# Seven products for eight in the gate and value matmuls of the last two token blocks

## The diff under test

In the last two blocks a step computes [gate; value] (2 x 128 rows) for two tiles from a weight matrix A and an input B, each cut in 2 x 2: A11, A12 are the two contraction halves (256) of gate, A21, A22 those of value; B11, B21 the halves of the first tile, B12, B22 those of the second. With S1 to S4 and T1 to T4 as sums and differences of these, seven products of 6 matmuls give the four results. S1 to S4 are made on GpSimd in each step (WA, WB), T1 to T4 on VectorE once for each phase (XW in the first layer, Y in the second). P1, P6, P7 and P4 add up in one bank of PSUM; ScalarE copies the sum out after each of the first three (p1, u2, u3). P2 has a bank of its own; P5 and then P3 share one. The result: gate of tile 1 is P1 + P2, of tile 2 P1 + P6 + P5 + P3, value of tile 2 P1 + P6 + P7 + P5, of tile 1 P1 + P6 + P7 + P4. Products of step j + 1 stand between those of step j. The two value buffers of weights move to the memory of the first stage, and a fourth raw weight buffer is added for the second.

```diff
+
+
+    PRODUCTS = {"P1": ("A11", "B11"), "P2": ("A12", "B21"), "P3": ("S4", "B22"), "P4": ("A22", "T4"),
+                "P5": ("S1", "T1"), "P6": ("S2", "T2"), "P7": ("S3", "T3")}
+    A_PLACE = {x: n for n, x in enumerate(("A11", "A12", "S1", "A22", "S2", "S3", "S4"))}
+    B_PLACE = {x: n for n, x in enumerate(("B11", "B21", "B22", "T1", "T2", "T3", "T4"))}
+
+    HALF_ROWS = ((0, 0), (0, 1), (1, 0), (1, 1), (1, 2), (1, 3), (0, 2), (0, 3))
+
+    SPLITS = (("B11", "B22", "T1", "T2", "B21", "T3", "T4"), ("B11", "T1", "T2", "B21", "T3", "T4", "B22"))
+    MADE = (("T1", "T3", "T2", "T4"), ("T1", "T2", "T3", "T4"))
...
+    def step_order(ph):
+
+        last = ph == PHASES - 1
+        for x in ("P1", "P5", "Y4", "P6", "Y5", "P2", "Y6"):
+            if x[0] == "P":
+                yield x, ph, 0, 0
+            elif phases[ph][1]:
+                yield "Y", ph, int(x[1]), 0
+            else:
+                yield "XW", phases[ph][0], int(x[1]), 0
+        if ph == STAGE1 * MLPS:
+            yield "WB", ph, 1, 0
+        for j in range(FT):
+            more = j + 1 < FT
+            if more:
+                yield "P1", ph, j + 1, 0
+            yield "E1", ph, j, 0
+            yield "P7", ph, j, 0
+            if j:
+                yield "E2", ph, j - 1, 0
+                yield "P5", ph, j, 0
+            yield "C2", ph, j, 0
+            if j + 2 < FT or not last:
+                yield ("WA",) + next_step(ph, j + 2) + (0,)
+            if more:
+                yield "P6", ph, j + 1, 0
+            if j and (more or not last):
+                yield ("WB",) + next_step(ph, j + 1) + (0,)
+            if j in (5, 6):
+                yield "WO", ph, j - 5, 0
+                yield "US", ph, j - 5, 0
+            yield "P4", ph, j, 0
+            if more:
+                yield "P2", ph, j + 1, 0
+            yield "P3", ph, j, 0
+        yield "E2", ph, FT - 1, 0
...
+            gate2, val2 = u2_gate2_val2[:, W:2 * W], u2_gate2_val2[:, 2 * W:3 * W]
+
+            out_sb2 = [u2_gate2_val2[:, n * DM:(n + 1) * DM] for n in range(2)]
+            u3 = sb(two, "u3", [P, W])
+            gate1 = sb(two, "gate1", [P, W])
+            u_sp2 = [sb(two, f"u_sp2_{i}", [P, 2, 2 * W], F32R) for i in range(U_RING)]
             u_raw2 = sb(two, "u_raw2", [P, FT, 2 * W])
-            u_sp2 = [sb(two, f"u_sp2_{i}", [P, 2, 2 * W], F32R) for i in range(U_RING)]
-            out_sb2 = [sb(two, f"out_sb2_{i}", [P, DM]) for i in range(2)]
         u_flat = u_raw1[:, :, :].rearrange("p f w -> p (f w)")
...
         out_sb1 = [u_flat[:, n * DM:(n + 1) * DM] for n in range(2)]
@@ -335,11 +454,8 @@
...
-            return raw[raw_use[kind, n - n % 2] % RAW_RING][:, n % 2, :, :].rearrange("p t f -> p (t f)")
...
+        def x_block(t, name):
+
+            h, c = {"B11": (0, 0), "B12": (1, 0), "B22": (1, 2), "B21": (0, 2), "T1": (0, 0), "T3": (1, 0), "T2": (1, 2), "T4": (0, 2)}[name]
+            c0 = (BLOCK_FIRST[t] + h) * W
+            col, step = (0, c0) if c0 < XCOLS < c0 + W else (c0 % XCOLS, W // 2)
+            base = x_t[:, c, col:col + W // 2]
+            return bass.AP(base.tensor, base.offset, [base.ap[0], [XCOLS, 2], [step, 2], [1, W // 2]])
...
+        def a_blocks(n, part, first, last):
+            x = a_sp[n % GV_RING][:, part, A_PLACE[first]:A_PLACE[last] + 1, :, :]
+            return x.rearrange("p b t f -> p (b t f)")
...
+        def wa_blocks(n):
+
+            return (raw_pair(n, 0), "A11", "A12"), (s2[:, :, :].rearrange("p t f -> p (t f)"), "S2", "S2")
+
+        def wb_blocks(n):
+            return (s34[n % 2][:, :, :, :].rearrange("p b t f -> p (b t f)"), "S3", "S4"), (raw_pair(n, 1), "S1", "A22")
...
+                elif kind == "WA":
+                    n = step2(a, b)
+                    s3, s4 = (s34[n % 2][:, x, :, :].rearrange("p t f -> p (t f)") for x in range(2))
+                    s2_flat = s2[:, :, :].rearrange("p t f -> p (t f)")
+                    k = raw_use["gv", a * FT + b]
+                    pool.wait_ge(raw_loaded[raw_places[k]], raw_count[k] * 32)
+                    if n == 0:
+                        pool.wait_ge(ring_done, RINGS)
+                    else:
+                        pool.wait_ge(wa_lo_done, 2 * n)
+                    if n >= 2:
+                        pool.wait_ge(wb_lo_done, 2 * (n - 2) + 1)
+                    apart(pool)
+                    nc.gpsimd.tensor_tensor(s3, raw_block(n, "A11"), raw_block(n, "A21"), ALU.subtract).then_inc(s_made, 1)
+                    pool.wait_ge(s_made, 4 * n + 1)
+                    apart(pool)
+                    nc.gpsimd.tensor_tensor(raw_block(n, "A21"), raw_block(n, "A21"), raw_block(n, "A22"), ALU.add).then_inc(s_made, 1)
+                    pool.wait_ge(s_made, 4 * n + 2)
+                    nc.gpsimd.tensor_tensor(s2_flat, raw_block(n, "A21"), raw_block(n, "A11"), ALU.subtract).then_inc(s_made, 1)
+                    pool.wait_ge(s_made, 4 * n + 3)
+                    nc.gpsimd.tensor_tensor(s4, raw_block(n, "A12"), s2_flat, ALU.subtract).then_inc(s_made, 1)
+                elif kind == "WB":
+                    n = step2(a, b)
+                    for x, (src, first, last) in enumerate(wb_blocks(n)):
+                        pool.wait_ge(wb_hi_done, 2 * n + x + 1)
+                        apart(pool)
+                        nc.gpsimd.tensor_tensor(a_blocks(n, LO, first, last), src, a_blocks(n, HI, first, last).bitcast(FP32),
+                                                ALU.subtract).then_inc(wb_lo_done, 1)
...
+            def make_t(ph, name):
+                first, second = {"T1": ("B12", "B11"), "T3": ("B22", "B12"), "T2": ("B22", "T1"), "T4": ("B21", "T2")}[name]
...
+                nc.vector.tensor_tensor(x_block(t, name), x, y, ALU.subtract).then_inc(t_made, 1)
...
+                elif kind == "XW":
+                    ph = a * MLPS
+                    if b == 0:
+                        dve.wait_ge(xn_done, rms0[a] * KT + 2 * KT)
+                    if b == 1:
+                        split_lo(ph, "B11")
+                        make_t(ph, "T1")
+                    elif b == 2:
+                        split_lo(ph, "B22")
+                        make_t(ph, "T3")
+                        make_t(ph, "T2")
+                    elif b == 3:
+                        split_lo(ph, "T1")
+                    elif b == 4:
+                        split_lo(ph, "T2")
+                        split_lo(ph, "B21")
+                        make_t(ph, "T4")
+                    elif b == 5:
+                        split_lo(ph, "T3")
+                    elif b == 6:
+                        split_lo(ph, "T4")
...
+                elif kind == "Y":
+                    if b == 0:
+                        split_lo(a, "B11")
+                    elif b == 1:
+                        make_t(a, "T1")
+                    elif b == 2:
+                        make_t(a, "T2")
+                        split_lo(a, "T1")
+                    elif b == 3:
+                        split_lo(a, "T2")
+                        split_lo(a, "B21")
+                        make_t(a, "T3")
+                    elif b == 4:
+                        make_t(a, "T4")
+                        split_lo(a, "T3")
+                    elif b == 6:
+                        split_lo(a, "T4")
+                        split_lo(a, "B22")
...
+                elif kind == "WA":
+                    n = step2(a, b)
+                    for x, (src, first, last) in enumerate(wa_blocks(n)):
+                        dve.wait_ge(wa_hi_done, 2 * n + x + 1)
+                        nc.vector.tensor_tensor(a_blocks(n, LO, first, last), src, a_blocks(n, HI, first, last).bitcast(FP32),
+                                                ALU.subtract).then_inc(wa_lo_done, 1)
+                elif kind == "P2":
+                    n = step2(a, b)
+                    dve.wait_ge(p1_taken, n + 1)
+                    dve.wait_ge(p_ready["P2"], n + 1)
+                    if n:
+                        dve.wait_ge(si1_done, n)
+                    apart(dve)
+                    nc.vector.tensor_tensor(gate1[:, :], psum[:, product_bank(kind, a, b), 0:W], p1[:, :], ALU.add
+                                            ).then_inc(gate1_done, 1)
+                elif kind == "C2":
+                    n = step2(a, b)
+                    dve.wait_ge(u3_taken, n + 1)
+                    dve.wait_ge(p_ready["P5"], n + 1)
+                    if n:
+                        dve.wait_ge(u2_done, n)
+                    rows_gone(a, b, dve)
+                    apart(dve)
+                    nc.vector.tensor_tensor(val2, psum[:, product_bank("P5", a, b), 0:W], u3[:, :], ALU.add
...
+                elif kind in PRODUCTS:
+                    n, bank = step2(a, b), product_bank(kind, a, b)
+                    a_name, b_name = PRODUCTS[kind]
+                    if kind == "P1":
+                        pe.wait_ge(wa_lo_done, 2 * n + 1)
```

(74 more changed lines are left out.)

361 lines of the change are left out of this document (322 added, 39 removed).

## What the kernel has to compute

```python
# attention: causal softmax(q kT / 8 + bias of cumulated s) v, for B=4, H=8, S=576, D=64
x = attention.transpose(0, 2, 1, 3).reshape(2304, 512)
# first gated layer, on rows with RMS norm
xn = x / sqrt(mean(x * x) + 1e-6) * rms_g
g = xn @ w_gate                   # 512 -> 1536
x = (g * sigmoid(g) * (xn @ w_val)) @ w_out      # 1536 -> 512
# second gated layer, other weights, no norm
g = x @ w2_gate
out = (g * sigmoid(g) * (x @ w2_val)) @ w2_out
```

## Where the time went without the edit

| what | value |
| --- | --- |
| time, median of 3 runs | 1182.82 us (1182.48 to 1183.6) |
| time of the profiled execution | 1181.2 us |
| its span in the trace | 1179.4 us |
| TensorE busy | 1117.9 us, 95% |
| VectorE busy | 590.8 us, 50% |
| ScalarE busy | 529.7 us, 45% |
| GpSimd busy | 540.5 us, 46% |
| granted TensorE clock, mean | 0.987 of full |

### Profiler output for the unedited kernel

The page is one execution under the profiler, slowest core; times in us unless marked ns, Lnnn a source line. Parts: engine busy times, 40 slices in busy tenths (PEclk is TensorE's granted clock), DMA queues, the critical chain, the costliest instruction groups (busy, mean ns, idle before and its releaser), DMA issues.

```text
span 1179.4 us, 18475 instructions
## 1 busy us (share of the span) xinstructions
PE 1117.9 (95%) x6468; PEld 1036.1 (88%) x6468; DVE 590.8 (50%) x1260; ACT 529.7 (45%) x1105; POOL 540.5 (46%) x534
## 2 busy tenths in 40 slices
PE   5867999998899999997899999999999999999998
PEld 4656999997789889985799999999789999999986
DVE  6887557647666876666322433224632243322332
ACT  5765555555566666664322333223442233322323
POOL 3664667657567776674332332233223243232321
PEclk9986999999999999999999999999999999999999
DMA  7532554444444544422312221222131221112211
GB/s 178 148 91 77 137 147 139 115 126 120 137 129 128 158 120 120 116 73 72 99 54 72 72 64 45 71 60 84 54 107 56 70 85 59 52 56 72 72 36 54
DMA packets 184059, 109.88 MB, mean 93 GB/s; under 512 B 64865, under 2 KB 163169, under 8 KB 183969
## 3 DMA queue, kind: packets, MB, share of 16 engines
q1 hardware_dynamic: 181536, 108.12, 32.1%
q10 hardware_dynamic: 2432, 0.59, 0.2%
HBM read 103.88 MB, written 4.79 MB: 92 GB/s over the span
## 4 chain that ended last, share of the span: by engine, by line
PE 52%; DVE 2%; issue 1%; ACT 1%; DMA 0%; POOL 0%; SPq 0%; ACTq 0%; POOLq 0%
PE psum L1074 34%; PE psum L965 17%; DVE u_sp L735 1%; DMA out<-out_sb 0%; DVE xs L807 0%; ACT wo_sp L852 0%; PE psum L1057 0%; PE psum L1042 0%; DVE sq_sum L792 0%; DVE x_t L802 0%; ACT u_sp L859 0%; ACT out_sb L951 0%; POOL probs L684 0%; POOL wo_sp L650 0%; PE psum L1022 0%
## 5 line engine op out<-in xcount | busy, mean ns | idle before, releaser
L1074 PE MATMUL psum<-xs,gv_sp 128*128 128x384 f32 x3456 | 636.8, 340 | 0.0
L1074 PEld LDWEIGHTS psum<-xs,gv_sp 128*128 128x128 f32 x3456 | 592.6, 188 | 8.2 <-issue 4.6
L643 POOL TENSOR_TENSOR gv_sp<-raw,gv_sp 128x1024 fp32r<-128x1024 f32 x96 | 230.2, 2398 | 359.4 <-ACT gv_sp L845 358.4
L650 POOL TENSOR_TENSOR wo_sp<-raw,wo_sp 128x512 fp32r<-128x512 f32 x96 | 130.4, 1360 | 168.1 <-ACT wo_sp L852 168.1
L735 DVE TENSOR_TENSOR u_sp<-u_raw,u_sp 128x384 fp32r<-128x384 f32 (+1 forms) x96 | 131.9, 1375 | 120.3 <-ACT u_sp L859 119.9
L936 ACT ACTIVATE th<-psum 128x384 f32<-128x384 f32 x144 | 70.7, 491 | 237.9 <-PE psum L1074 237.3
L814 DVE SCALAR_TENSOR_TENSOR th<-th,psum 128x384 f32<-128x384 f32 x144 | 79.3, 551 | 187.9 <-ACT th L936 187.6
L965 PE MATMUL psum<-wo_sp,u_sp 128*128 128x512 f32 x648 | 158.3, 402 | 14.0 <-DVE u_sp L735 12.9
L965 PEld LDWEIGHTS psum<-wo_sp,u_sp 128*128 128x128 f32 x648 | 121.7, 190 | 47.6 <-DVE u_sp L735 17.4
L965 PE MATMUL psum<-u_sp,wo_sp 128*128 128x384 f32 x864 | 159.0, 340 | 1.1 <-POOL wo_sp L650 0.8
L965 PEld LDWEIGHTS psum<-u_sp,wo_sp 128*128 128x128 f32 x864 | 148.2, 188 | 3.5 <-issue 2.6
(11 more groups left out here) (73 smaller groups left out, 777.0 us busy)
## 6 DMA issues: line engine op xcount, KB each, us to landing
raw<-in_moe_w_gate SPq DMA_DIRECT2D x96, 256.0 KB, 3.0
raw<-in_moe_w_val SPq DMA_DIRECT2D x96, 256.0 KB, 3.4
raw<-in_moe_w_out SPq DMA_DIRECT2D x96, 256.0 KB, 2.9
cum_bc<-cum_scratch SPq DMA_DIRECT2D x32, 288.0 KB, 4.5
cum_tail<-cum_scratch SPq DMA_DIRECT2D x32, 144.0 KB, 3.8
v_raw<-in_v SPq DMA_DIRECT2D x32, 128.0 KB, 2.4
q_raw<-in_q SPq DMA_DIRECT2D x30, 128.0 KB, 2.5
k_raw<-in_k SPq DMA_DIRECT2D x30, 128.0 KB, 2.5
```

The source lines that it names most:

```text
L643: nc.gpsimd.tensor_tensor(gv_sp[n % GV_RING][:, LO, :, :, :].rearrange(flat), raw_tiles("gv", n), gv_sp[n % GV_RING][:, HI, :, :, :].rearr ...
L650: nc.gpsimd.tensor_tensor(wo_sp[n % WO_RING][:, LO, :], raw_tiles("wo", n), wo_sp[n % WO_RING][:, HI, :].bitcast(FP32), ALU.subtract).then ...
L1074: mm = nc.tensor.matmul(psum[:, bank, 0:W], w_sp[:, w, int(g), kt, :], x_sp[:, x, kt, c * W:(c + 1) * W], start=kt == 0 and (w, x) == PASS ...
```

## Forecast, written ahead of the run

The prediction took TensorE as the limit in the last two blocks' gate and value products: 1182.8 us less 49.7 for removed matmuls, plus 20 given back in waits, makes 1153 us, with a range of 1139 to 1168.

## On the chip

The edit saved 1.5% of the run time.

The changed kernel took 1164.39 us, the median of 4 runs (1162.97 to 1165.53), against 1182.65 us for the kernel before (1180.23 to 1183.6): 18.3 us less, a ratio of 0.9848 with a 95% interval of 0.9828 to 0.9868. Its profiled execution has a span of 1160.9 us.

What follows compares the result with a forecast made beforehand.

Steps and rivals of the forecast that it cites:

- this term: Gate and value products of the last two blocks: 288 matmuls leave TensorE's path, 49.7 us saved.
- 20 us given back: Whole kernel: 4 us in split steps, 8 and 3 at starts from down sums, 5 before the second stage.
- the entry of the second stage: Before the second stage TensorE already waits 9.2 us on VectorE's splits; the added ones cost some 5 us more.
- The two steps of each phase that also split u and the output weights: Gate and value phases: only these steps wait, half a microsecond each, 4 us in all.
- the work of each engine in a step: Gate and value step: ScalarE 4.7 us, VectorE 5.6 to 6.2, GpSimd about 5.5; all fit in 7.25.
- The rival that the prediction named: VectorE and GpSimd slow each other, steps exceed 8.5 us, 60 us given back, near 1195 us; chance of slower 0.06.
- three starts: Phase starts from the down sums: VectorE's splits and differences cost 4 us at each of two, 3 at the last block.

## Afterwards

### Why the prediction was right in direction and 11 us too low

The main cause of the measured outcome is TensorE's own time: 288 matmuls of 173 ns left the stage in which nothing else set the end, 49.9 us. With those matmuls put back as a repeated product and all else left changed, the kernel took 1202.7 us against 1164.4: 38.3 us of the 49.7 show there, and the rest fills waits. The prediction had this term as 49.7 us, and it holds. It forecast 20 us given back, for 1153 us; measured were 31.5 us in the traces, for 1164.4 us, inside the range of 1139 to 1168. Of these, 23.9 were lost in the four gate and value parts, 6.0 at the entry of the second stage, and 1.6 lie ahead of it.

**The two steps of each phase that also split u and the output weights: 4 us forecast, 13 measured.** This is the step that failed. Each such pair lost 3.2 us in three of the phases and 3.6 in the first. The forecast had added the work of each engine in a step and found it under 7.25 us, and it was: in a regular step VectorE was busy 6.13 of 7.20 us, GpSimd 6.06, and TensorE did not wait. It then took half a microsecond for a step with 1.6 us more on VectorE and 1.4 on GpSimd. By its own figures (VectorE 5.6 to 6.2 us, GpSimd 5.5) that is 7.2 to 7.8 and 6.9 us of work in 7.25. Measured, the longer of the two steps took 9.09 us in the third phase, with VectorE busy for 8.62 and GpSimd for 8.15 of it; in the shorter one VectorE stood 1.3 to 1.6 us for ScalarE's high part of u, a wait between the rows that no sum of work holds. Changes of the kernel show that both rows were late at once. With ScalarE's part of the split made earlier, VectorE's part had no wait and took 0.95 us in place of 1.73, but the kernel took 1163.4 us and TensorE stood for GpSimd instead. With GpSimd's sums cut to 32 columns in place of 256, and so not computed in full, it took 1155.2 us, and TensorE still stood 0.97 us in each of these steps. With both it took 1146.4 us, and 462 matmuls ran in one row through both steps. Moving VectorE's split of u behind the last product gained nothing (1167.9 us), moving the split of the output weights there cost 13 us (1177.7 us).

**VectorE and GpSimd slow each other.** The forecast used a split of 384 columns that took 1107 ns near GpSimd's work for VectorE's splits, but took its other passes at 0.6 us. Those with both inputs in SBUF took 929, 897 and 646 ns, and came down to 597, 621 and 567 when GpSimd's sums worked on 32 columns; passes with one input in PSUM took 0.55 us in either case. The Trainium skill, on the page "SBUF — State Buffer", section "Who interferes with whom", says that a VectorE instruction with two SBUF inputs contends with a GpSimd instruction that reads SBUF, and one with at most one SBUF input, outside the 2-port perf modes, does not. This case's traces agree, by these same numbers. In regular steps the slower passes did not hold TensorE up. How much of the 13 us of the two long steps is due to them is not shown, as the narrow sums shorten GpSimd's own row too. The rival that the prediction named, steps of over 8.5 us throughout and 1195 us, did not come.

**The starts and ends of the phases: 11 us forecast at three starts, about 6 measured at all four; nothing forecast for the ends, about 5 measured.** A start lost 1.1 to 1.2 us in three phases and 2.7 us in the first, so the three that were priced at 11 us lost 3.4: the preparation of the blocks was hidden by the products far better than the sum of its passes said. At each start TensorE stood for ScalarE's copy of the second step's P1. At the two starts behind a norm a table load of ScalarE stands ahead of that copy, which the forecast did not have; ScalarE at the start of the third phase:

```profile
876.19 1.28 ACT L1410 ACT_TABLE_LOAD   x1 [0.47 <-DVE gate L1171]
877.48 0.52 ACT L1410 ACTIVATE th<-gate 128x384 f32<-128x384 f32 x1
877.91 0.47 ACT L1388 ACTIVATE p<-psum 128x384 f32<-128x384 f32 x1
```

The kernel before has the same load (1.28 us, from 877.46) and lost nothing there. At the other two starts ScalarE's split of the last block stands in this place. No run takes either away, so their share is not shown. At the end of a phase the last product P3 waited 0.87 to 0.89 us for the value sum in three phases, with only P4 between, and 0.23 us in the fourth. There GpSimd had no more sums to make, and VectorE's two passes ahead of that value sum took 0.56 us each in place of 1.09 and 0.98. With GpSimd's sums narrow the wait was 0.2 us in all four. The two misses nearly cancel, which is luck: 11 us forecast for starts and ends, about 11 measured, but not in the places forecast.

**The entry of the second stage: 5 us forecast, 6.0 measured.** Here all waits of TensorE are ended by VectorE, as was said, and VectorE was busy for all of the 10 us from 550 to 560. Its groups from 540 to 581 us in the changed kernel, columns: busy us, mean ns, idle before:

```profile
L1117 DVE SCALAR_TENSOR_TENSOR x_t<-x_t,g_col,sq_sum 128x384 f32<-128x384 f32 x8 | 9.0, 1167 | 0.0
...
L1019 DVE TENSOR_TENSOR x_t<-x_t 128x768 f32<-128x768 f32 x4 | 5.9, 1489 | 0.0
...
L1004 DVE TENSOR_TENSOR b_sp<-x_t,b_sp 128x768 fp32r<-128x768 f32 x5 | 4.6, 945 | 0.0
```

Four differences T (L1019) took 5.9 us and five splits of blocks (L1004) 4.6, where splits of tiles had taken 6.4; and the eight passes of the norm (L1117) took 9.0 us, 1167 ns each, against 605 ns before. The first six ran while GpSimd was splitting the first step's weights and the output weights and making the sums of the second step; the last two, with GpSimd idle, took 0.57 us each. That part was not in the forecast, nor were the 2.7 us of VectorE's splits of the first two steps' weights (eight splits of u took 7.6 us against 8.9 before). Handing VectorE's work over did not cure it: with the four differences made on GpSimd the entry took 4.3 us longer and the kernel 1165.4 us.

Some 1.6 us of the difference between the two traces lie in the first stage, where traces of one kernel's variants scatter by 3.8 us; that is left open.

### What to carry to other kernels

When matmuls are traded for work on other engines, add up each engine's work for the regular step, and again for every step that carries something extra: two engines busy for 85% of a step of 7.2 us had no room for a pass of 1.5 us more, and each engine takes its list in order, so the overrun lands on whatever stands behind it. Add to the work what one engine waits for another at such a place. Where the rows of two engines are late at once, easing one only moves the wait; to see it, ease both, and read who ends TensorE's wait after each edit. Price a VectorE pass with two SBUF inputs by what it takes beside a busy GpSimd (here 0.65 to 0.93 us for 384 columns, not 0.6).

### What the runs showed of the hardware that was not expected

TensorE's granted clock fell at the entry, and it added hardly any time. Windows of the changed kernel there, us, busy time (instructions) of TensorE, weight loads, VectorE, ScalarE and GpSimd, then granted clock:

```profile
570.00:575.00 5.00, 1.31 (x4) 0.49 (x2) 5.00 (x6) 1.83 (x4) 1.67 (x1) 0.50 0.11 34
575.00:580.00 5.00, 4.64 (x13) 3.70 (x14) 3.77 (x5) 2.12 (x3) 0.00 (x0) 0.59 0.39 109
```

TensorE had stood 2.5 us up to 559.2 and 2.9 us up to 567.9 us. Over the row of 9 down matmuls that followed the granted clock was 0.64 on the average, and the row took 3.41 us where 2.37 us is usual; from 570 to 575 us it was 0.50, its lower level of 1.2 GHz; most of that stretch lies in TensorE's longest wait, of 4.0 us. The Trainium skill, page "TensorE: Matmul & The Clock Gate", part 1, says that the idle state is the throttled one and that activity releases it; the window of 575 to 580 us at 0.59 and the full clock behind 580 us agree. The slow row was no loss: in the kernel with the split of the output weights put behind the last product, which is the same up to there, this row ran in 2.37 us from 567.90, TensorE then stood 5.09 us in place of 4.04, and the next row began at 575.35 in place of 575.36, as VectorE set the time. The 18 matmuls straight ahead of the first product took 6.17 us, but in the kernel before 6.00, behind a wait of 3.65 us, so it is hardly a part of the difference either (0.2 us).

Which of two engines pays for the sharing went by which began first. GpSimd's split of 512 columns for the output weights had a median of 1.30 us in the second stage of the kernel before. There, at 699.72 us, it began ahead of VectorE's split of u (700.31) and took 1.29 us, and VectorE's took 1.52. In a split step of the changed kernel VectorE's split of u began first (774.31), and GpSimd's (775.19) took 2.01 us. With ScalarE's part made earlier VectorE's split of u took 0.95 us at 772.84, and GpSimd's split of weights that began at the same time took 2.10.
